# A ring of three input chunks, a transfer that adds, and half a tap moved from VectorE to GpSimd

### What does this kernel compute?

```python
w = exp(weight_gen - max over K); w = w / (w.sum(-1) + 1e-9)      # (4, 3584, 8, 7)
out[b, s, h, :] = sum over k of w[b, s, h, k] * x_pad[b, s + k, h, :]   # 7 taps, 6 rows of halo
logits = out @ phi                          # (14336, 192) @ (192, 32)
slot_input = softmax(logits, axis=0).T @ out
slot_out[e] = relu(slot_input[e] @ w1[e]) @ w2[e]
y = softmax(logits, axis=1) @ slot_out      # then a top-1 mixture of 8 experts, F = 1024
```

### What does the change do?

x lies in a ring of three chunks behind one halo: a chunk in slot 0 is loaded with its halo, the others without. GpSimd no longer adds its two products; a DMA transfer that it issues adds one to the other. GpSimd makes half of tap 4's product (4 of 8 tokens) and adds to it the same half of tap 2's product, so TensorE takes 6 of 12 blocks of tap 2. The order of GpSimd's shift of the next chunk's weights and of VectorE's steps changes, the loops over chunks are unrolled on SyncE, GpSimd and VectorE, and sw1 is loaded after chunks outside slot 0, sw2a after the last chunk. The diff is cut to its core.

```diff
--- before
+++ after
@@ sizes and tiles
+PT = 4
+XP = PT * D // P
+ADDED = 2
+NX = 3
-        x_raw, o = at("x_raw", r0, [P, 2, (J + HALO) * D])
+        x_raw, o = at("x_raw", r0, [P, (HALO + NX * J) * D])
-        w_pool, o = at("w_pool", o, [P, 2, J * H, K - KV])
+        w_pool, o = at("w_pool", o, [P, 2, J * H, K - KV + 1])
+        def window(c, t, n):
+            at = (c % NX) * J + t
+            return x_raw[:, at * D:(at + n) * D]
@@ SyncE, load(c)
                 wait_for(sp, last_tap, c - 1)
                 wait_for(sp, pool_last, c - 1)
+                wait_for(sp, part_tap, c - 1)
...
+                elif slot == 0:
+                    sp.dma_start(x_raw[:, 0:(HALO + J) * D], x_d[:, c * JD - HALO * D:(c + 1) * JD]).then_inc(x_in[slot], 16)
                 else:
-                    sp.dma_start(x_raw[:, par, :], x_d[:, bass.ds(c * JD - HALO * D, JD + HALO * D)]).then_inc(x_in[par], 16)
+                    sp.dma_start(x_raw[:, (HALO + slot * J) * D:(HALO + (slot + 1) * J) * D],
+                                 x_d[:, c * JD:(c + 1) * JD]).then_inc(x_in[slot], 16)
@@ SyncE, order of the loads
-            for c in (2, 3):
-                load(c, c % 2)
-                sp.dma_start(sw2a[:, c - 2], sw2_d[:, c - 2]).then_inc(sw2_in, 16)
-            with sp.Fori(4, 4 + E - 1, 2) as c:
-                load(c, 0)
-                sp.dma_start(sw1[:, bass.ds(c - 4, 1)], sw1_d[:, bass.ds(c - 4, 1)]).then_inc(sw1_in, 16)
...
+            e = 0
+            for c in range(2, C):
+                load(c)
+                if c % NX != 0:
+                    sp.dma_start(sw1[:, e:e + 1], sw1_d[:, e:e + 1]).then_inc(sw1_in, 16)
+                    e += 1
+            for e in range(E2):
+                sp.dma_start(sw2a[:, e], sw2_d[:, e]).then_inc(sw2_in, 16)
@@ GpSimd
                 else:
-                    wait_for(pool, pool_add, c)
+                    wait_for(pool, pool_add, 16 * c)
...
+            def part_product(c, par):
+                t = K - KV
+                wait_for(pool, term, KV * c)
+                xs = heads(window(c, t, PT))
+                ws = w_pool[:, par, 0:PT * H, t:t + 1].broadcast_to([P, PT * H, G])
+                nc.gpsimd.tensor_tensor(heads(prod[:, KV - 1, 0:PT * D]), xs, ws, ALU.mult).then_inc(part_tap, 1)
+
             def sums(c, par, last):
                 pool_product(c, par, KV, KV + par)
-                if not last:
-                    w_shift(c + 1, 1 - par)
                 pool_product(c, par, KV + 1, KV + 2)
                 if last:
+                    part_product(c, par)
                     return
+                w_shift(c + 1, 1 - par)
                 pool.wait_ge(pool_tap, c + 1)
                 pool.wait_ge(pool_last, c + 1)
-                nc.gpsimd.tensor_tensor(prod[:, KV + par, :], prod[:, KV + par, :], prod[:, KV + 2, :], ALU.add).then_inc(pool_add, 1)
+                nc.gpsimd.dma_start(prod[:, KV + par, :], prod[:, KV + 2, :], accum_op=ALU.add).then_inc(pool_add, 16)
+                part_product(c, par)
+                pool.wait_ge(part_tap, c + 1)
+                pool.wait_ge(tap, (KV - 1) * c + ADDED + 1)
+                part = prod[:, KV - 1, 0:PT * D]
+                nc.gpsimd.tensor_tensor(part, part, prod[:, ADDED, 0:PT * D], ALU.add).then_inc(part_add, 1)
@@ TensorE
-                add_term(c, k, k == 0, k == KV - 1 and final(c))
+                    if final(c):
+                        pe.wait_ge(part_tap, c + 1)
+                    else:
+                        pe.wait_ge(part_add, c + 1)
+                add_term(c, k, k == 0, k == KV - 1 and final(c), XP if k == ADDED and not final(c) else 0)
             def pool_term(c, par):
-                pe.wait_ge(pool_add, c + 1)
+                pe.wait_ge(pool_add, 16 * (c + 1))
@@ VectorE, product(c, par, k)
+                if k == ADDED:
+                    wait_for(dve, part_add, c)
+                j = PT if k == KV - 1 else 0
-                nc.vector.tensor_tensor(prod[:, k, :].rearrange("p (a g) -> p a g", g=G), xs, ws, ALU.mult).then_inc(tap if k < KV - 1 else last_tap, 1)
+                nc.vector.tensor_tensor(prod[:, k, j * D:].rearrange("p (a g) -> p a g", g=G), xs, ws, ALU.mult).then_inc(tap if k < KV - 1 else last_tap, 1)
@@ VectorE, step(c, par)
+                if live(c + 1):
+                    w_sums(c + 1, 1 - par)
                 if live(c - 2) and not drain(c):
                     gather(c - 2, par)
                 if live(c + 1):
-                    w_sums(c + 1, 1 - par)
+                    w_recip(c + 1)
                 if live(c):
                     product(c, par, 3)
                 if live(c + 1):
-                    w_recip(c + 1)
+                    w_norms(c + 1, 1 - par, True)
                 if live(c):
                     product(c, par, 4)
                 if live(c + 1):
-                    w_norms(c + 1, 1 - par)
+                    w_norms(c + 1, 1 - par, False)
```

More of the change, by code:

```diff
@@ L184, in mixed_experts @@
         w_exp, o = at("w_exp", o, [P, 2, J * H * KS])
-        y_all, o4 = at("y_all", r3, [P, T * D])
-        gl, o6 = at("gl", r3 + (T - 3 * B) * D * 4, [P, T, 2 * E])
+        y_all, o4 = at("y_all", r3a, [P, T * D])
+        gl, o6 = at("gl", r3a + (T - 3 * B) * D * 4, [P, T, 2 * E])
         assert o6 <= o4
@@ L214, in mixed_experts @@
         halo_set, halo_in = sem("halo_set"), sem("halo_in")
-        x_in = [sem("x_in0"), sem("x_in1")]
+        x_in = [sem(f"x_in{k}") for k in range(NX)]
         w_in = [sem("w_in0"), sem("w_in1")]
@@ L219, in mixed_experts @@
         pool_tap, pool_last, pool_add = sem("pool_tap"), sem("pool_last"), sem("pool_add")
+        part_tap, part_add = sem("part_tap"), sem("part_add")
         term = sem("term")
@@ L323, in _, with load @@
         def _(sp):
-            def load(c, par):
+            def load(c):
                 wait_for(sp, w_ex, c - 1)
-                sp.dma_start(w_raw[:, par, :], w_d[:, bass.ds(c * JW, JW)]).then_inc(w_in[par], 16)
+                sp.dma_start(w_raw[:, c % 2, :], w_d[:, c * JW:(c + 1) * JW]).then_inc(w_in[c % 2], 16)
+                slot = c % NX
                 wait_for(sp, last_tap, c - 1)
                 wait_for(sp, pool_last, c - 1)
-                if isinstance(c, int) and c == 0:
-                    sp.dma_start(x_raw[:, 0, HALO * D:], x_d[:, 0:J * D]).then_inc(x_in[0], 16)
+                wait_for(sp, part_tap, c - 1)
+                if c == 0:
+                    sp.dma_start(x_raw[:, HALO * D:(HALO + J) * D], x_d[:, 0:JD]).then_inc(x_in[0], 16)
                     sp.wait_ge(halo_set, 1)
@@ L334, in load @@
                         lo, hi = b * PB + 1, b * PB + 1 + HL
-                        sp.dma_start(x_raw[lo:hi, 0, 0:HALO * D], x_d[lo - 1:hi - 1, (T - HALO) * D:T * D]).then_inc(halo_in, 16)
-                else:
-                    sp.dma_start(x_raw[:, par, :], x_d[:, bass.ds(c * JD - HALO * D, JD + HALO * D)]).then_inc(x_in[par], 16)
-            load(0, 0)
+                        sp.dma_start(x_raw[lo:hi, 0:HALO * D], x_d[lo - 1:hi - 1, (T - HALO) * D:T * D]).then_inc(halo_in, 16)
+                elif slot == 0:
+                    sp.dma_start(x_raw[:, 0:(HALO + J) * D], x_d[:, c * JD - HALO * D:(c + 1) * JD]).then_inc(x_in[slot], 16)
+                else:
+                    sp.dma_start(x_raw[:, (HALO + slot * J) * D:(HALO + (slot + 1) * J) * D],
+                                 x_d[:, c * JD:(c + 1) * JD]).then_inc(x_in[slot], 16)
+            load(0)
             sp.wait_ge(phi_set, 1)
@@ L344, in _ @@
             sp.dma_start(phi_sb[:, 3, :], phi[D - P:D, :]).then_inc(ph_in, 16)
-            load(1, 1)
+            load(1)
             sp.dma_start(wg_sb[:, :, 0:E], wg_d).then_inc(wg_in, 16)
             sp.dma_start(wg_sb[:, :, E:2 * E], wo_d).then_inc(wg_in, 16)
-            for c in (2, 3):
-                load(c, c % 2)
-                sp.dma_start(sw2a[:, c - 2], sw2_d[:, c - 2]).then_inc(sw2_in, 16)
-            with sp.Fori(4, 4 + E - 1, 2) as c:
-                load(c, 0)
-                sp.dma_start(sw1[:, bass.ds(c - 4, 1)], sw1_d[:, bass.ds(c - 4, 1)]).then_inc(sw1_in, 16)
[L355 to L358, removed]
+            e = 0
[6 more added lines that the diff above has]
+                sp.dma_start(sw2a[:, e], sw2_d[:, e]).then_inc(sw2_in, 16)
             sp.wait_ge(term, KV * (C - 1) + K - 1)
@@ L426, in _ @@
         def _(pool):
-            nc.gpsimd.memset(x_raw[:, 0, 0:HALO * D], 0.0).then_inc(halo_set, 1)
+            nc.gpsimd.memset(x_raw[:, 0:HALO * D], 0.0).then_inc(halo_set, 1)
             nc.gpsimd.memset(phi_sb[:, :, :], 0.0).then_inc(phi_set, 1)
@@ L450, in w_shift, with heads @@
                                         ALU.subtract).then_inc(w_sub, 1)
+            def heads(v):
+                return v.rearrange("p (a g) -> p a g", g=G)
             def pool_product(c, par, k, dst):
                 if k == KV:
```

(54 more changed lines are left out.)

### What did one profiled run look like?

The page is one execution under the profiler, slowest core; times in us unless marked ns, Lnnn a source line. Parts: engine busy times, 40 slices in busy tenths (PEclk is TensorE's granted clock), DMA queues, the critical chain, the costliest instruction groups (busy, mean ns, idle before and its releaser), DMA issues.

```text
span 523.4 us, 12531 instructions
## 1 busy us (share of the span) xinstructions
PE 509.4 (97%) x4064; PEld 472.6 (90%) x4064; DVE 407.0 (78%) x829; ACT 277.6 (53%) x612; POOL 222.5 (43%) x215
## 2 busy tenths in 40 slices
PE   6799999999999999999999999999999999999995
PEld 5699998899999659999999999999999999999995
DVE  6999999999999484777767776676766767677774
ACT  2244445444544353666555665656655566655662
POOL 5997888888874030522111521112511122111230
PEclk9999999999999999999999999999999999999999
DMA  8555666676320676140100241000330000100001
GB/s 266 182 186 185 197 219 226 222 209 209 123 106 2 205 234 187 36 137 31 62 30 30 83 117 60 30 30 31 109 122 30 30 31 31 60 30 30 30 31 68
DMA packets 35963, 55.49 MB, mean 106 GB/s; under 512 B 3164, under 2 KB 28700, under 8 KB 34264
## 3 DMA queue, kind: packets, MB, share of 16 engines
q1 hardware_dynamic: 35808, 54.76, 32.5%
q10 hardware_dynamic: 120, 0.28, 0.3%
HBM read 36.68 MB, written 11.01 MB: 91 GB/s over the span
## 4 chain that ended last, share of the span: by engine, by line
PE 90%; DVE 3%; DMA 2%; ACT 2%; POOL 1%; issue 1%; ACTq 0%; SPq 0%; DVEq 0%; POOLq 0%
PE bank L1035 33%; PE bank L784 20%; PE bank L1037 15%; PE bank L1007 11%; PE bank L815 3%; PE bank L826 3%; PE bank L852 2%; ACT xcT L594 1%; DMA x_raw<-in_x 1%; DMA w1e<-in_moe_w 1%; DVE logit L1251 1%; DVE prod L1173 1%; DVE rmx L1247 1%; PE bank L1049 1%; PE bank L842 1%
## 5 line engine op out<-in xcount | busy, mean ns | idle before, releaser
L1035 PE MATMUL bank<-w2s,h_hi 128*128 128x384 f32 x896 | 266.1, 353 | 0.0
L1037 PE MATMUL bank<-w2s,h_lo 128*128 128x192 f32 x896 | 224.2, 250 | 0.0
L1478 DVE SCALAR_TENSOR_TENSOR h_lo<-bank,h_hi 128x512 fp32r<-128x512 f32 x224 | 154.9, 691 | 72.8 <-ACT h_hi L735 60.1
L735 ACT ACTIVATE h_hi<-bank 128x512 fp32r<-128x512 f32 x224 | 135.1, 603 | 118.2 <-PE bank L1007 118.1
L1037 PEld LDWEIGHTS bank<-w2s,h_lo 128*128 128x128 f32 x896 | 170.4, 190 | 9.2
L1035 PEld LDWEIGHTS bank<-w2s,h_hi 128*128 128x128 f32 x896 | 168.9, 189 | 0.0
L525 POOL TENSOR_TENSOR y_all<-y_even 128x192 f32<-128x192 f32 x55 | 32.9, 598 | 228.1 <-ACT y_even L729 228.1
L784 PE MATMUL bank<-ident,prod 128*128 128x128 f32 x1020 | 119.3, 273 | 2.4 <-DVE prod L1173 2.4
L1173 DVE TENSOR_TENSOR prod<-x_raw,bank 128x1536 f32<-128x1536 f32 x70 | 119.8, 1745 | 0.1
L784 PEld LDWEIGHTS bank<-ident,prod 128*128 128x128 f32 x1020 | 111.9, 140 | 8.6 <-issue 4.5
L1007 PE MATMUL bank<-cT,gs 128*128 (+1 forms) x224 | 92.8, 415 | 0.1
(11 more groups left out here) (144 smaller groups left out, 383.1 us busy)
## 6 DMA issues: line engine op xcount, KB each, us to landing
x_raw<-in_x SPq DMA_DIRECT2D x13, 1344.0 KB, 5.8
out<-y_all SPq DMA_DIRECT2D x28, 384.0 KB, 2.4
sw<-in_moe_w SPq DMA_DIRECT2D x8, 768.0 KB, 8.5
cT<-eT_hi SPq DMA_DIRECT2D x32, 112.0 KB, 2.3
cT<-eT_lo SPq DMA_DIRECT2D x32, 112.0 KB, 2.3
w_raw<-in_weight_gen SPq DMA_DIRECT2D x14, 224.0 KB, 8.2
sw2b<-in_moe_w SPq DMA_DIRECT2D x1, 3072.0 KB, 16.2
sw2a<-in_moe_w SPq DMA_DIRECT2D x2, 768.0 KB, 8.1
```

What stands on the lines that cost most here:

```text
L735: nc.scalar.activation(h_hi[:, fc % 4, :], p_h[fc % 2][:, :], ACT.Relu).then_inc(hi_sb, 1)
L1035: nc.tensor.matmul(y_bank(par, s)[:, 0:2 * D], h_hi[:, fc % 4, s * P:(s + 1) * P], w2s[:, fc, :], start=(fc == 0), stop=False)
L1037: mm = nc.tensor.matmul(y_bank(par, s)[:, D:2 * D], h_lo[:, fc % 4, s * P:(s + 1) * P], w2s[:, fc, 0:D], start=False, stop=(fc == FC - 1))
L1478: nc.vector.scalar_tensor_tensor(h_lo[:, fc % 4, :], p_h[fc % 2][:, :], 0.0, h_hi[:, fc % 4, :].bitcast(F32), ALU.max, ALU.subtract).then_ ...
```

### What were the times without the change?

| what | before |
| --- | --- |
| time, median of 3 runs | 525.5 us (524.79 to 528.04) |
| time of the profiled execution | 525.17 us |
| span of the profiled execution | 523.4 us |
| TensorE busy, whole span | 509.4 us (97%) |
| VectorE busy, whole span | 407.0 us (78%) |
| GpSimd busy, whole span | 222.5 us (43%) |
| busy from 30 to 160 us (the chunks): TensorE, VectorE, GpSimd | 129.52, 128.12, 112.55 of 130 us |
| DMA share and rate in that stretch | 0.59, 189 GB/s |
| granted TensorE clock | 1.0 throughout |

### What was predicted before the run?

TensorE was taken to set the pace of the 14-chunk stage, with VectorE nearly as full. 12 x 0.56 = 6.7 us won less 2.8 us lost at the start gave 3.9 us net, from 525.5 to 521.6 us, range 516 to 533 us.

### Faster or slower?

The edit hardly moved the run time (+0.37%).

The changed kernel takes 526.99 us (median of 17 runs, 526.23 to 530.17) against 525.34 us for the kernel before on the same chip: a ratio of 1.0037, 95% interval 1.0025 to 1.0049. It is 1.65 us slower, where 3.9 us less had been forecast. The profiled execution spans 525.4 us, 2.0 us more than before.

The account below looks back on a forecast made before the run.

Parts of the forecast that it names:

- The period: Steady 14-chunk stage: TensorE's bound falls from 11.61 to 10.95 us; a period of 11.05 us expected, 0.56 us less.
- GpSimd's row and the adding transfer: Steady chunks: GpSimd's work 9.8 us, 1.15 us left for the issue; transfer 6.6 us, ring 10.4 us plus the issue.
- The weights moved in the load order stay off the chain: Load order around the chunks: the moved weight loads were claimed to stay off the chain; no time was charged.
- The strongest way to slower: Chunks: adding transfer takes 8 us or more beside loads, ring 12.5 us, kernel about 539 us; slower had chance 0.27.
- The start: First chunk: the shift of chunk 1's weights comes after GpSimd's second product, 2.83 us later, and nothing gives that back.

### Why was the prediction wrong?

**Main cause.** The change does shorten the steady chunks, by 0.65 us each, and loses all of it in two places. The one that turned the sign is shown by one edit: the two 768 KB loads of the slot experts' weights (sw2a), which the change issues behind the last chunk's loads with nothing to wait for, share the DMA engines with the last adding transfer. That transfer took 10.58 us against a median of 6.2, and TensorE waited 2.8 us for it and then worked at a lower clock. With these loads issued after the transfer the kernel took 522.80 us against 526.99, 0.9952 of the kernel before (0.9928 to 0.9975): faster, not slower. The second is a start 4.75 us later, where 2.8 had been forecast. Against the forecast, these loads cost 4.2 us more and the start about 2 us more; the chunks between won 0.7 us more.

**The period: right.** The forecast took 0.65 us off TensorE's 11.61 us for six transposes fewer, and allowed 11.05 us for the other engines. It came to 10.96 us, on TensorE. From the first copied sums to the last slot sums, with the sw2a loads out of the way, it is 146.32 us against 153.72: 7.4 us won where 6.7 were forecast.

**GpSimd's row and the adding transfer: right in size, and partly by luck.** Half a product took 1.80 us and not 1.42, half a sum 1.83 and not 1.73. The issue of the transfer, which the forecast could not price and allowed 1.15 us, took 0.60 us, so the whole row of 10.83 us still fits under TensorE's period, with 0.13 us to spare. The transfer's median of 6.2 us stands against an estimate of 6.6 from a 1,344 KB load; no run tried another size, so that it costs twice its bytes is not shown.

**"The weights moved in the load order stay off the chain": wrong, and the step that turned the sign.** The forecast put these loads at nothing and gave no reason. In the kernel before, the DMA engines were nearly idle by then (share 0.02 from 150 to 153 us); in the changed kernel the loads and the adding transfer fill them (share 1.09 there, as the profile counts it). The strongest way to slower had been sought in the right transfer, but as 8 us in every chunk; it was 10.6 us in one. The Trainium skill, page "DMA: Bandwidth & Descriptors", section "Issuing engines are not separate DMA queues", states that transfers issued by any engine run on the same 16 DMA engines and interleave. By that rule a transfer issued by GpSimd gets no lane of its own, and the trace agrees: 10.58 us beside those loads, 6.3 us without.

**The start: 4.75 us and not 2.8, and more than the shift holds it.** The forecast charged the later shift of chunk 1's weights, 2.83 us, and nothing else. The shift is on the chain of the changed kernel, and VectorE waits 2.92 us behind it. But with the shift put back for chunk 0 the kernel took 526.12 us, 0.9 us less, and with TensorE's clock held at the start as well as the sw2a loads moved 522.59 us with the shift put back against 522.07 without (the intervals overlap): putting it back gains nothing that these runs show.

Two other things hold the start. One is TensorE's clock: it had nothing to do for 4.99 us while VectorE waited for the shift and then made its next product, and ran the next 28 transposes at 1.2 GHz for most of their 5.57 us; with seven unused matmuls in that wait the clock stayed at 2.4 GHz and the kernel took 525.25 us, 1.7 us less. The Trainium skill, page "TensorE: Matmul & The Clock Gate", section "What's actually happening", states that the clock follows how busy TensorE has lately been; the trace agrees (0.50 behind the empty wait, 1.00 with it filled). The other is GpSimd's new row of work with the adding transfer at its end, in the first two chunks. With the shift put back and the clock held, the first transfer lands at 22.93 us and the first sums are copied at 23.67, against 20.14 in the kernel before. With the shift left where the change put it and the clock held, the first sums wait for VectorE and TensorE instead (copies at 22.43 to 22.75 us), and the second chunk's transfer, issued at 26.38 or 26.70 us, then holds TensorE for 0.45 or 0.88 us. The second chunk's sums are copied at 31.83 us in the kernel before, at 35.93 in the changed one, and at 34.15 to 34.90 in the three runs with the clock held: 2.3 to 3.1 us of the start remain. The forecast priced the transfer's delay for the steady chunks only, where the next chunk's work hides it, and not for the first ones, where little does.

**What stays open.** With both the sw2a loads moved and the matmuls added the kernel took 522.07 us, 0.7 us under the loads alone and not 1.7; the intervals overlap. In its profile the second chunk's transfer takes back most of the gain at the start. That the transfers of the first two chunks are the rest of the loss there is read from the chains; no run made these sums in another way.

### What carries over to other kernels?

When work moves from an engine to a DMA, the DMA engines join the critical ring: look in the timeline at every transfer that will be in flight beside it, above all at loads with no wait of their own, and issue those after it; here one such wait, with the lower clock behind it, was worth 4.2 us. A better period says nothing of the first and last chunk: follow the new row of work once from the arrival of the data, through the first two chunks, with nothing in front to hide it. And when a change makes TensorE wait at the start, charge the lower clock behind the wait as well as the wait, as here 1.7 us.

### What did the runs show of the hardware?

- An adding transfer of 768 KB from SBUF to SBUF took 5.6 us at best, 6.2 us in the median, 7.8 us in one chunk with loads beside it and 10.6 us beside the sw2a loads. Its issue held GpSimd for 0.60 us, and the half product right behind took 1.80 us, against 1.51 us in the last chunk, where no issue stands ahead of it (1.54 us with the sw2a loads moved, where VectorE and the DMA engines are busy beside it). That the issue makes the difference is likely by this, but no run varied it alone.
- TensorE's clock fell to 0.50 in a single wait of 4.99 us (0.80 from 16 to 18 us, 0.50 from 18 us). With the shift put back it fell behind a wait of 2.26 us (0.77 from 16 to 18 us) and stayed at 0.50 through one of 2.00 us. With the sw2a loads moved as well, the same work, with waits of 2.28 and 2.89 us, kept 1.00 until 22 us and had 0.52 from 22 to 24 us: the same start can keep its clock longer in another execution.
